# Centroid similarities with the operands exchanged: centroids as 32-column weights in four column groups, tokens streamed

### Which function is being tuned?

```python
q_assign = np.argmax(np.einsum('bhsd,hcd->bhsc', q_n, c_n), axis=-1)
k_assign = np.argmax(np.einsum('bhsd,hcd->bhsc', k_n, c_n), axis=-1)
mask = q_assign[:, :, :, None] == k_assign[:, :, None, :]
scores = scale * np.matmul(q, k.transpose(0, 1, 3, 2))
scores = np.where(mask, scores, -1000000000.0)
scores = scores - np.max(scores, axis=-1, keepdims=True)
attn = np.exp(scores)
attn = attn / (np.sum(attn, axis=-1, keepdims=True) + 1e-09)
return np.matmul(attn, v).astype(np.float32)
```

### What was edited?

Weights and streamed operand change places. Each of four fp32 matmuls has the 128x32 centroid block as weight and 384 tokens of q or k streaming, and writes its own 32 partitions of the same bank: (first half q, first half k, second half q, second half k). The result has centroids on the partitions, so ScalarE copies the 128x384 block to SBUF once and TensorE transposes three 128x128 tiles back into the bank, one slot later. Tiles of tokens then lie in another order, which `masks` and the constants QG and KG follow. Ahead of the first step the order of both pairs' similarities changes, and there are more `warm` matmuls. The loop over pairs of steps is written out on TensorE alone.

```diff
-QG = (2 * G, 0)
-KG = (3 * G, G)
+QG = (G, 0)
+KG = (3 * G, 2 * G)
...
+    def flat_sims(q):
+
+        if isinstance(q, int) and q == 1:
+            return probs[0][:, 0:HALF]
+        return cwin[:, :, :].rearrange("p g c -> p (g c)")
...
+        def keep_sims(q, bank=side):
+            act.wait_ge(sims_made, q + 1)
+            if not (isinstance(q, int) and q < 2):
+                act.wait_ge(onehot_step, 5 * q)
+            act.activation(flat_sims(q), bank[:, 0:HALF], ACT.Copy).then_inc(sims_kept, 1)
...
                     exps(p, n + 1, cut)
                 elif back:
                     exps(q, 0, cut_next)
+                if front and n == sims_slot(p):
+                    keep_sims(q + 1)
...
+        keep_sims(0)
+        keep_sims(1, ps_v[:, 0, :])
         keep_onehots(0)
...
-        def sims(q, i, n, x, t, to=side):
-            if x == 0 and t == 0:
-                pe.wait_ge(qk_in[i], 32 * (n + 1))
-            groups = to[:, 0:KC * 4 * C].rearrange("p (t h x c) -> p t h x c", t=KC, h=2, x=2)
-            mm = pe.matmul(groups[:, t, :, x, :], (qraw, kraw)[x][i][:, t * P:(t + 1) * P], cblk[:, q, :],
-                           start=True, stop=True)
-            if x == 1 and t == KC - 1:
-                mm.then_inc(sims_ready, 1)
+        def sims(q, i, n, to=side):
+
+            pe.wait_ge(qk_in[i], 32 * (n + 1))
+            for half in range(2):
+                for x in range(2):
+                    rows = slice((2 * half + x) * G, (2 * half + x + 1) * G)
+                    mm = pe.matmul(to[rows, 0:HALF], cblk[:, q, :], (qraw, kraw)[x][i][:, half * HALF:(half + 1) * HALF],
+                                   start=True, stop=True)
+            mm.then_inc(sims_made, 1)
+
+        def turn_sims(q, to=side):
+
+            pe.wait_ge(sims_kept, q + 1)
+            for t in range(KC // 2):
+                mm = pe.transpose(to[:, t * P:(t + 1) * P], flat_sims(q)[:, t * P:(t + 1) * P], ident[:, :])
+            mm.then_inc(sims_ready, 1)
...
-            oh = onehot[:, :, :].rearrange("p (t g) c -> p t (g c)", t=KC)
+            oh = onehot[:, :, :].rearrange("p (t a g) c -> p a t (g c)", t=KC // 2, a=2)
...
-                    for _ in range(2 if isinstance(p, int) and p == 0 or n == 0 else 1):
-                        if similarities and n >= sims_slot(p):
-                            sims(q + 1, i, place + 1, *similarities.pop(0))
+                    if front and (n, site) == (sims_slot(p), 0):
+                        sims(q + 1, i, place + 1)
+                    if front and (n, site) == (sims_slot(p) + 1, 0):
+                        turn_sims(q + 1)
...
-        for x in range(2):
-            for t in range(KC):
-                sims(0, 0, 0, x, t)
-        for t in range(KC):
-            sims(1, 1, 0, 0, t, ps_v[:, 0, :])
+        sims(0, 0, 0)
+        sims(1, 1, 0, ps_v[:, 0, :])
+        turn_sims(0)
+        warm(2)
+        turn_sims(1, ps_v[:, 0, :])
+        warm(3)
         masks(0)
-        for t in range(2):
-            sims(1, 1, 0, 1, t, ps_v[:, 0, :])
+        warm(2)
         spread(0, 0)
         spread(0, 1, ps_v[:, 1, :])
-        for t in range(2, KC):
-            sims(1, 1, 0, 1, t, ps_v[:, 0, :])
+        warm(2)
...
-        with pe.Fori(1, PAIRS // 2 - 1) as it:
+        for it in range(1, PAIRS // 2 - 1):
```

More of the change, by code:

```diff
@@ L204, in build @@
     v_in = [sem(f"v_in{i}") for i in range(2)]
-    sims_ready = sem("sims_ready"); onehot_step = sem("onehot_step")
+    sims_made = sem("sims_made"); sims_kept = sem("sims_kept"); sims_ready = sem("sims_ready"); onehot_step = sem("onehot_step")
     hasw_ready = sem("hasw_ready")
@@ L1012, in _, with tile_of @@
     def _(pe):
-        def sims(q, i, n, x, t, to=side):
-            if x == 0 and t == 0:
-                pe.wait_ge(qk_in[i], 32 * (n + 1))
-            groups = to[:, 0:KC * 4 * C].rearrange("p (t h x c) -> p t h x c", t=KC, h=2, x=2)
-            mm = pe.matmul(groups[:, t, :, x, :], (qraw, kraw)[x][i][:, t * P:(t + 1) * P], cblk[:, q, :],
-                           start=True, stop=True)
-            if x == 1 and t == KC - 1:
-                mm.then_inc(sims_ready, 1)
+        def sims(q, i, n, to=side):
[11 more added lines that the diff above has]
+            mm.then_inc(sims_ready, 1)
         def masks(q):
             pe.wait_ge(onehot_step, 5 * q + 5)
-            oh = onehot[:, :, :].rearrange("p (t g) c -> p t (g c)", t=KC)
+            oh = onehot[:, :, :].rearrange("p (t a g) c -> p a t (g c)", t=KC // 2, a=2)
+            def tile_of(t):
+                return oh[:, t // (KC // 2), t % (KC // 2), :]
             for t in range(KC):
-                pe.matmul(counts_bank(q)[:, HALF:HALF + P], oh[:, t, :], onesb[:, :], start=(t == 0), stop=(t == KC - 1))
+                pe.matmul(counts_bank(q)[:, HALF:HALF + P], tile_of(t), onesb[:, :], start=(t == 0), stop=(t == KC - 1))
             for t in range(KC):
-                mm = pe.transpose(turned_onehots(q)[:, t * P:(t + 1) * P], oh[:, t, :], identb[:, :])
+                mm = pe.transpose(turned_onehots(q)[:, t * P:(t + 1) * P], tile_of(t), identb[:, :])
             mm.then_inc(masks_ready, 1)
@@ L1120, in step @@
             q = p + 1
-            similarities = [(x, t) for x in range(2) for t in range(KC)] if front else []
             for n in range(SLOTS):
```

### Where does the old version spend its time?

How to read it: one execution, slowest core, us unless ns; L and a number is a source line. 1 busy time by engine, 2 the same in 40 slices (tenths; PEclk the granted TensorE clock), 3 DMA queues, 4 the chain that set the end, 5 groups by cost and what they waited for, 6 DMA issues and landing times.

```text
span 692.1 us, 10685 instructions
## 1 busy us (share of the span) xinstructions
PE 669.7 (97%) x3686; PEld 616.5 (89%) x3686; DVE 409.1 (59%) x741; ACT 328.4 (47%) x658; POOL 272.5 (39%) x198
## 2 busy tenths in 40 slices
PE   8789999999999999989999999999799999999998
PEld 6578888888787886789999999998799999999998
DVE  3756677777878778974762544417547368244140
ACT  2557767677777867873361524325121333133030
POOL 7676666666566649000000000499143495000000
PEclk7799999999999999999999999999899999999999
DMA  7161725344360603040000000340000020000010
GB/s 230 52 178 34 173 63 145 86 120 121 85 144 15 160 1 122 31 132 22 0 0 0 0 0 1 138 136 1 1 0 1 1 71 23 23 35 24 35 36 34
DMA packets 30473, 42.81 MB, mean 62 GB/s; under 512 B 15328, under 2 KB 18144, under 8 KB 30432
## 3 DMA queue, kind: packets, MB, share of 16 engines
q1 hardware_dynamic: 30432, 42.28, 21.7%
HBM read 22.61 MB, written 3.15 MB: 37 GB/s over the span
## 4 chain that ended last, share of the span: by engine, by line
PE 81%; DVE 9%; issue 4%; ACT 2%; POOLq 2%; DMA 1%; DVEq 0%; POOL 0%; ACTq 0%; SPq 0%
PE ps_v L1111 7%; PE ps_x L1221 7%; PE ps_x L1223 7%; PE ps_x L1222 7%; PE ps_s L1221 6%; PE ps_s L1222 6%; PE ps_s L1223 6%; PE ps_v L1221 5%; PE ps_v L1222 5%; PE ps_v L1223 5%; PE ps_s L1087 4%; PE ps_x L1063 4%; PE ps_s L1088 4%; DVE halfmax L1450 2%; PE ps_s L1019 2%
## 5 line engine op out<-in xcount | busy, mean ns | idle before, releaser
L1450 DVE TENSOR_REDUCE halfmax<-ps_x 128x1 f32<-128x384 f32 x186 | 101.2, 553 | 53.8 <-PE ps_x L1063 52.1
L636 POOL TENSOR_TENSOR plo<-whole,phi 128x768 fp32r<-128x768 f32 x42 | 76.7, 1827 | 61.4 <-ACT phi L788 60.1
L1063 PE MATMUL ps_x<-k,q 128*128 128x384 f32 (+1 forms) x186 | 89.3, 483 | 4.4 <-DVE halfmax L1450 3.3
L1111 PE MATMUL ps_v<-probs,vones 128*128 128x384 f32 x200 | 80.9, 491 | 0.1
L1087 PE MATMUL ps_s<-q,k 128*128 128x384 f32 x192 | 70.0, 365 | 0.6 <-ACT phi L788 0.6
L508 POOL TENSOR_SCALAR t1h<-stage 128x1536 fp32r<-128x1536 f32 x1 | 1.5, 1473 | 161.2 <-PE ps_x L1223 161.2
L1088 PE MATMUL ps_s<-q,k 97*128 97x384 f32 (+1 forms) x192 | 64.9, 338 | 0.0
L787 ACT ACTIVATE whole<-ps_s 128x384 f32<-128x384 f32 x84 | 41.7, 496 | 31.8 <-PE ps_s L1088 31.3
L790 ACT ACTIVATE probs<-ps_s 128x384 f32<-128x384 f32 x100 | 44.5, 496 | 18.6 <-PE ps_s L1088 18.1
L1063 PEld LDWEIGHTS ps_x<-k,q 128*128 128x128 f32 (+1 forms) x186 | 35.9, 193 | 19.3 <-DVE halfmax L1450 7.6
L1675 DVE TENSOR_TENSOR xt<-xt,ps_x 128x384 f32<-128x384 f32 x16 | 8.9, 553 | 68.4 <-PE ps_x L1223 68.4
(11 more groups left out here) (341 smaller groups left out, 1896.4 us busy)
## 6 DMA issues: line engine op xcount, KB each, us to landing
k<-kh SPq DMA_DIRECT2D x28, 192.0 KB, 3.3
q<-qh SPq DMA_DIRECT2D x28, 192.0 KB, 3.6
qraw<-in_q_t SPq DMA_DIRECT2D x8, 384.0 KB, 4.5
kraw<-in_k_t SPq DMA_DIRECT2D x8, 384.0 KB, 5.1
vones<-in_v SPq DMA_DIRECT2D x16, 192.0 KB, 4.1
stage<-in_w_ch SPq DMA_DIRECT2D x4, 768.0 KB, 5.7
out_t<-xt SPq DMA_DIRECT2D x16, 192.0 KB, 1.9
k<-kl SPq DMA_DIRECT2D x14, 192.0 KB, 3.9
```

The source lines that it names most:

```text
L636: pool.tensor_tensor(plo[k % 2][:, :], whole[k % 2][:, :], f32(phi[k % 2][:, :]), ALU.subtract).then_inc(plo_done, 1)
L1063: pe.matmul(rough_bank(q, n), q1[i][h][r, t * P:(t + 1) * P], k1[i][h][r, half * HALF:(half + 1) * HALF], start=True, stop=True).then_inc( ...
L1111: mm = pe.matmul(dst, vones[i][h][:, c, :], whole_probs(n, cut)[:, cols], start=(c == 0), stop=(c == KC - 1))
L1450: dve.tensor_reduce(halfmax[:, n // 2, n % 2:n % 2 + 1], rough_bank(q, n), AX.X, ALU.max).then_inc(halfmax_ready, 1)
```

### How long did it take before?

| | before |
|---|---|
| time, median of 3 runs (lowest to highest) | 692.01 us (689.37 to 692.11) |
| the profiled execution: its own time, its span | 693.88 us, 692.1 us |
| TensorE busy (share of the span) | 669.7 us (97%) |
| VectorE, ScalarE, GpSimd busy | 409.1, 328.4, 272.5 us |
| chain that ended last, share on TensorE | 81% |
| attention at the full clock, 60 to 240 us of the span | TensorE busy 177.6 of 180 us, VectorE 138.0, ScalarE 130.3 |
| granted TensorE clock, 0 to 20, 20 to 30, 60 to 240 us | 0.70, 0.74, 1.00 |

### What happened to the run time?

Run time went down by 0.69%.

| | before | changed |
|---|---|---|
| median (lowest to highest) | 690.59 us (689.37 to 692.11) | 685.54 us (685.38 to 686.85) |
| profiled execution: its own time, its span | 693.88, 692.1 us | 686.00, 684.2 us |
| ratio to before, 95% interval | | 0.9931 [0.9917, 0.9945] |

The change makes the kernel 5.05 us, 0.7%, faster. Timed once more on another occasion, the same changed kernel took 685.69 us beside 691.04 us for the kernel before, 0.9928 [0.9907, 0.9949].

The account below looks back on a forecast made before the run. The prediction took TensorE to bound the attention stage. From 692.0 us it took 4.5 us for six steps, 1 us for the start and some 0.5 us for the written-out loop, 6.0 us in sum: 686.0 us, range 681.0 to 690.0 us.

Parts of the forecast that it names:

- six steps: Attention steps: a pair costs about 1.95 us, a saving of 0.75 us a pair and 4.5 us over six steps.
- the start: Ahead of the first step: pair 1's last matmuls leave the way of the rough products, 1 us gained.
- the loop written out: TensorE's loop over pairs of steps: writing it out gives some 0.5 us.
- The size of the overlap: A pair's four fp32 similarity matmuls: two passes each, in order, only neighbours overlap, five pass times of 0.33 us.
- The term for the four matmuls: A pair's four 384-column fp32 similarity matmuls on TensorE: 1.65 us, between 2.6 us in sequence and 0.66 us all at once.
- the transposes, taken at 0.3 us: A pair's three TensorE transposes: about as long as three of the row maxima, under 0.49 us, taken as 0.3 us.
- TensorE time taken away should show almost in full: Attention stage: TensorE, busy 29.63 of 30 us, bounds it, so time removed there shortens the kernel almost as much.
- whether the extra copy is ready for the transposes: ScalarE's extra copy in a step: some 0.5 us, behind two exponentials, should end just before the transposes come.
- The wait of VectorE for pair 0: Ahead of the first step: VectorE waits 4.55 us for pair 0's similarities in the kernel before.
- The way to the slower side: Column groups do not overlap at all, the start loses 3 us: 696 us; slower by over 0.5% given 0.07.
- the term for the steps: Attention steps if column groups do not overlap: a pair costs 2.9 us instead of 2.7 us.

### Why was the prediction right, and where steps of it missed?

The forecast was 4.5 us from six steps, 1 us from the start, 0.5 us from the loop written out, 686.0 us; measured were 685.54 us, beside 690.59 us for the kernel before. The direction and the mechanism are right: TensorE time taken out of the attention, and pair 1's matmuls out of the way at the start. That the sum comes out so close is in part luck, since two errors in it cancel.

- **Main cause, shown.** TensorE sets the pace of the attention, and the similarities of a pair cost it 1.32 us instead of 2.7 us, since the four 32-column matmuls run at once: 0.88 us for all four against 2.80 us when they were made to write one column group. With that alone undone the kernel took 694.12 us beside 691.88 us for the kernel before, so the exchange of operands without the overlap would have been a loss. The Trainium skill, "TensorEngine Tiling (Array Packing)", Key Properties, says that different tiles can run weight loads and matmuls in parallel; the trace agrees, with four starts within 0.02 us. The same page of the Trainium skill also says there that a change of the tiling mode drains the engine; the trace shows some 0.1 us ahead of the group and 0.1 us behind it.
- **The size of the overlap, missed.** The prediction reckoned that an fp32 matmul's two passes follow each other on their column group, so that only neighbours overlap: five pass times, 1.65 us. The trace has the four first passes together and then the four second passes together, two pass times of 0.35 us and a tail. The term for the four matmuls was 1.65 us and measured 0.99 us with its edges; the transposes, taken at 0.3 us, measured 0.33 us.
- **"TensorE time taken away should show almost in full", missed.** TensorE's work shrank by 1.4 us a pair, and a steady step by 0.85 us (16.42 to 15.57 us, mean of three, between the same two points). The rest became a wait of 0.55 us: ScalarE's unbroken row from the first scores of the step to the key mask of the next pair now ends after TensorE has come to the first product that needs it. The prediction looked at one neighbour only, whether the extra copy is ready for the transposes (it was: it ended at 133.24 us, the transposes began at 133.78), and not at what else stands behind that copy in ScalarE's row. With the copy left out, 0.18 us of its 0.50 us came back a step. With the mask cut to 64 columns this wait was gone and the kernel took 683.26 us beside 685.69 us for the changed one, but the five steps were only 1.8 us shorter, not the 2.5 us that a wait of 0.5 us gone from each would give: the next wait, 0.4 us for one of VectorE's maxima, took its place. And it is not the shortness of the matmuls that made the wait: with all four in one column group it was as long, and the 1.92 us that the overlap takes from TensorE made 1.91 us of the step. The wait came with the exchange itself, which took most of the twelve small matmuls out from between the scores and the product and gave ScalarE a copy more; how much each of the two adds was not tried beyond the 0.18 us.
- **Six steps counted, five paid.** In step 0 TensorE waits for GpSimd's low parts in either kernel: 1.39 us before, 2.75 us after. The 1.4 us saved turned into waiting. The five steps after it are together 4.4 us shorter (162.22 to 157.82 us, between the same two points), all of it at full clock in both traces, against 4.5 us forecast: a saving nearly twice as large as reckoned on TensorE, for fewer steps and at 0.6 of its value.
- **The start: right within what can be told.** The prediction counted 1 us, for taking pair 1's last matmuls out of the way of the rough products. That is what the traces show: in the kernel before, VectorE waits 2.86 us for pair 1's similarities, with what the first rough product needs behind it; in the changed kernel it doesn't wait. Counted from the scaling of the centroids, the first rough product starts 2.0 us earlier (14.66 to 12.67 us), or about 1 us earlier than in the old kernel with only its loop written out (13.72 us), whose clock fell at 9.6 and not at 8.1 us. No run separates the new order from the clock there. The wait of VectorE for pair 0, which the prediction started from, did not get shorter beyond what it varies by: 4.55 and 3.03 us in the two traces of the old order, 3.50 and 4.63 us in the two of the new one, as pair 0's transposes now wait for pair 1's keys.
- **The loop written out: forecast 0.5 us.** Alone it gives 0.9996 [0.9979, 1.0013] of the kernel before, which allows 0.5 us and shows none. 4.4 and 1 to 2 us without it make 5.4 to 6.4 us, against 5.05 and 5.35 us in the two timings; what the low clock does from run to run (last section) is of the size of the difference.
- **The way to the slower side** named no overlap at all, and 696 us. With the overlap undone in the six steps, and not at the start, it came to 694.12 us beside 691.88. The direction was right, the size of the term for the steps was not: reckoned at 0.2 us a pair, 1.2 us in all, the five steps grew by 4.9 us (162.22 to 167.15), as the four matmuls took 2.80 us and the wait for ScalarE came on top.

### What carries over to other kernels?

Where a matmul streams only 32 columns against a full 128-column weight, exchange the operands and put the pieces into different column groups: in fp32 four of them took 0.88 us instead of 2.80 us, and a copy with three transposes to get the old layout back was cheaper than what was saved. Before you count such a saving times the number of steps, follow for one step the in-order row of every engine that feeds the pacing one: what is taken out between the start of such a row and the product that waits for its end stops counting once the row is the longer one (here 0.85 of 1.4 us counted, and in the first step nothing), while what is taken out ahead of the row's start counts in full (1.91 of 1.92 us between one column group and four). A copy added to an engine costs what it pushes in that engine's row, not its own length (0.18 of 0.50 us here).

### What did the runs show of the hardware that was not expected?

**The two passes of fp32 matmuls in different column groups interleave.** The source has four matmuls, q and k in turn; the records have first pass q, k, q, k, then second pass q, k, q, k. In one column group the passes of a matmul stay together (two records at a time, 0.65 us a matmul). Whether the order is made ahead of the chip or by TensorE was not tried.

**The low-clock stretches move from run to run and make up most of the spread.** The granted clock is 1.00 or 0.50 of full speed (2.4 or 1.2 GHz). Of the kernel before, windows of 1 us ahead of the first step (busy us, granted clock, DMA share, GB/s):

```profile
7.00:8.00 1.00, 0.96 (x9) 1.00 0.93 332
8.00:9.00 1.00, 1.00 (x8) 0.55 0.57 125
...
25.00:26.00 1.00, 1.00 (x7) 0.92 0.00 0
```

and of the changed kernel:

```profile
16.00:17.00 1.00, 0.00 (x0) 1.00 0.01 2
17.00:18.00 1.00, 0.29 (x1) 0.64 0.00 0
...
24.00:25.00 1.00, 1.00 (x7) 0.94 0.00 0
```

So half speed held for about 17 us in one and 7 us in the other. Of the other runs, the one without the copy had it there for only about 3 us (9.3 to 12.7 us), and the one with the short mask not at all. Two more places have it in nearly every trace: after the wait for GpSimd in step 0 (44.6 to 48.0 us in the changed kernel; not in the run with one column group, where that wait was 0.86 us), and after a wait of 3.9 us that ends between 480 and 492 us. The run with twelve extra matmuls had a fourth, from 302 to 309 us, behind a wait of 2.60 us; from the last row-maxima transposes to the end it took 425.1 us, where the others took 421.2 to 422.6. Over 20 runs of the kernel before the lowest time, 689.69 us, has a mean clock of 0.987 and the highest, 694.78 us, one of 0.978; five runs of the changed kernel lie between 0.987 (686.85 us) and 0.995 (685.38 us). Over those 20 runs time and mean clock have a correlation of -0.90. The Trainium skill, "TensorE: Matmul & The Clock Gate", Part 1, says that the number of slow matmuls at the start varies from run to run of one kernel. The two traces of the changed kernel agree in part: their first half-speed stretch lies at 17.3 to 24.1 and at 15.1 to 21.9 us, with 19 and 18 matmuls in it. How much of the 5.05 us is owed to a better clock at the start, and not to shorter work, was not separated. The 4.4 us of the five steps are none of it, as the clock is 1.00 there in both traces. Of the rest, up to the first rough product the old order had TensorE's similarities in VectorE's way, so that half speed counted there (14.66 us with it from 8.1 us on, 13.72 with it from 9.6 us on, in the kernel with the loop alone written out).
